# Attention and two MLPs on one core: another order of the second MLP's work on ScalarE and VectorE

**Profile.** The page is one execution under the profiler, slowest core; times in us unless marked ns, Lnnn a source line. Parts: engine busy times, 40 slices in busy tenths (PEclk is TensorE's granted clock), DMA queues, the critical chain, the costliest instruction groups (busy, mean ns, idle before and its releaser), DMA issues.

```text
span 677.5 us, 12208 instructions
## 1 busy us (share of the span) xinstructions
PE 652.7 (96%) x4692; PEld 622.9 (92%) x4692; DVE 488.1 (72%) x966; ACT 358.6 (53%) x627; POOL 278.6 (41%) x227
## 2 busy tenths in 40 slices
PE   6899999999999998999999999999899999999997
PEld 5698888888898888999999999999899999999996
DVE  3798989998898983783433343335888888888886
ACT  3587878878797885431211122334544454445443
POOL 3878878787887457990000004774200000000000
PEclk8799999999999999999999999999899999999999
DMA  8656474635545003550000001332000010001001
GB/s 243 199 158 136 137 181 120 166 89 159 125 144 136 1 2 125 170 178 26 1 1 0 1 1 63 124 125 94 0 1 1 1 47 0 2 1 48 0 1 47
DMA packets 17626, 51.77 MB, mean 76 GB/s; under 512 B 2208, under 2 KB 3744, under 8 KB 17568
## 3 DMA queue, kind: packets, MB, share of 16 engines
q1 hardware_dynamic: 17568, 51.00, 26.3%
HBM read 32.11 MB, written 2.36 MB: 51 GB/s over the span
## 4 chain that ended last, share of the span: by engine, by line
PE 85%; DVE 6%; DMA 3%; POOL 2%; ACT 1%; issue 1%; SPq 1%; ACTq 0%; DVEq 0%
PE ps L778 28%; PE ps L805 28%; PE ps L723 12%; PE ps L751 11%; PE ps L736 5%; DVE prob L566 3%; DMA q_st<-q_raw 2%; DMA q_raw<-in_q_dram 1%; SPq L253 1%; DVE numer L634 1%; DMA w_raw<-in_w_dram 0%; POOL w_st L367 0%; POOL q_raw L322 0%; POOL prob L353 0%; DVE pT_lo L571 0%
## 5 line engine op out<-in xcount | busy, mean ns | idle before, releaser
L805 PE MATMUL ps<-g_hi,w_st 128*128 128x384 f32 x768 | 212.4, 337 | 6.7 <-DVE x_lo L662 2.8
L778 PE MATMUL ps<-x_hi,w_st 128*128 128x384 f32 x768 | 212.9, 338 | 0.0
L805 PEld LDWEIGHTS ps<-g_hi,w_st 128*128 128x128 f32 x768 | 141.0, 189 | 8.6 <-issue 3.1
L367 POOL TENSOR_TENSOR w_st<-w_raw,w_st 128x512 fp32r<-128x512 f32 x64 | 90.3, 1440 | 134.5 <-ACT w_st L455 134.5
L778 PEld LDWEIGHTS ps<-x_hi,w_st 128*128 128x128 f32 x768 | 140.7, 188 | 0.0
L778 PE MATMUL ps<-x_lo,w_st 128*128 128x384 f32 x384 | 129.9, 338 | 0.0
L805 PE MATMUL ps<-g_lo,w_st 128*128 128x384 f32 x384 | 129.2, 337 | 0.0
L566 DVE TENSOR_SCALAR_CACHE_REDUCE prob<-ps 128x1152 f32<-128x1152 f32 x72 | 97.6, 1356 | 22.9 <-PE ps L723 22.1
L723 PE MATMUL ps<-k_st,q_st 128*128 128x384 f32 x480 | 101.5, 350 | 11.2 <-DVE prob L566 7.8
L353 POOL TENSOR_SCALAR prob<-prob,recip 128x1152 f32<-128x1152 f32 x72 | 88.8, 1233 | 54.0 <-DVE recip L582 53.8
L571 DVE TENSOR_TENSOR pT_lo<-ps,pT_hi 128x640 fp32r<-128x640 f32 (+1 forms) x144 | 106.3, 751 | 2.6 <-ACT pT_hi L433 2.0
(11 more groups left out here) (56 smaller groups left out, 702.5 us busy)
## 6 DMA issues: line engine op xcount, KB each, us to landing
w_raw<-in_w_dram SPq DMA_DIRECT2D x32, 512.0 KB, 3.2
q_st<-q_raw SPq DMA_DIRECT2D x28, 288.0 KB, 4.8
v_raw<-in_v_dram SPq DMA_DIRECT2D x16, 288.0 KB, 4.9
q_raw<-in_q_dram SPq DMA_DIRECT2D x7, 576.0 KB, 4.5
k_raw<-in_k_dram SPq DMA_DIRECT2D x7, 576.0 KB, 6.2
k_st<-k_hi SPq DMA_DIRECT2D x14, 288.0 KB, 3.2
k_st<-k_raw SPq DMA_DIRECT2D x14, 288.0 KB, 4.0
out_dram<-y_out SPq DMA_DIRECT2D x12, 192.0 KB, 2.0
```

Source lines behind the costliest of these rows:

```text
L367: pool.tensor_tensor(w_slot(1, u % NF, c.start, c.stop), w_raw[:, u % NR, c], w_slot(0, u % NF, c.start, c.stop).bitcast(F32), ALU.subtract)\
L778: last = pe.matmul(up_bank(u), w_slot(a, ft, kt * P, kt * P + P), (x_hi, x_lo)[b][:, kt, tokens(bk)], start=(kt == 0 and n == 0), stop=(kt ...
L805: last = pe.matmul(down_bank(dt), w_slot(a, ft, DM + dt * P, DM + dt * P + P), (g_hi, g_lo)[b][:, u % NG, :], start=(ft == 0 and n == 0), ...
```

**Timings so far.**

| what | value |
|---|---|
| time, median of 3 runs | 678.39 us (676.33 to 678.95) |
| profiled execution, its own time | 679.3 us |
| its span in the profile | 677.5 us |
| TensorE busy (PE) | 652.7 us, 96% of the span |
| VectorE busy (DVE) | 488.1 us, 72% |
| ScalarE busy (ACT) | 358.6 us, 53% |
| GpSimd busy (POOL) | 278.6 us, 41% |
| chain that ended last | PE 85%, DVE 6%, DMA 3%, POOL 2% |

**Reference program.**

```python
def _moe_ref(x, w_in, w_out):
    h = x @ w_in
    g = np.maximum(0.01 * h, h)
    return (g @ w_out).astype(np.float32)

def _moe2_ref(x, w_in, w_out):
    h = x @ w_in
    sp = np.where(h > 20.0, h, np.log1p(np.exp(np.minimum(h, 20.0))))
    g = h * np.tanh(sp)
    return (g @ w_out).astype(np.float32)
```

**Modification.** In the second MLP, VectorE's loop puts the gate of unit s-1 ahead of the numerator of unit s, where the numerator stood first. On both engines the first MLP's blocks (`ended < NB`) are read out ahead of the guess and the gate of the same step; the second MLP's blocks stay at the end of it. On ScalarE the high parts of the last two units move by one step: that of unit 94 stands ahead of the last guess, that of unit 95 in the step behind it.

```diff
--- before.py
+++ after.py
@@ -521,17 +521,24 @@
                     slope(s)
                 elif s < UNITS:
                     expo_of_hidden(s)
-                if NM <= s - 2 < UNITS:
+                if NM <= s - 2 < UNITS - 2:
                     hi_of_mish(s - 2)
+                ended = (s - LAG) // NF if s >= LAG and (s - LAG) % NF == NF - 1 else None
+                if ended is not None and ended < NB:
+                    y_of_block(ended)
+                if s == UNITS - 1:
+                    hi_of_mish(s - 1)
                 if NM <= s < UNITS:
                     guess(s)
+                if s == UNITS:
+                    hi_of_mish(s - 1)
                 if EARLY <= s + EARLY < NF:
                     split_w_hi(s + EARLY)
                 done = s - LAG - 1 - (NB - 1) * NF
                 if 0 <= done < NF:
                     split_w_hi(NF + done)
-                if s >= LAG and (s - LAG) % NF == NF - 1:
-                    y_of_block((s - LAG) // NF)
+                if ended is not None and ended >= NB:
+                    y_of_block(ended)
 
         @block.vector
         def _(dve):
@@ -669,16 +676,19 @@
                         dve.tensor_copy(y_out[:, dt, tokens(bk)], down_bank(dt)).then_inc(y_dve, 1)
 
             for s in range(UNITS + LAG):
+                ended = (s - LAG) // NF if s >= LAG and (s - LAG) % NF == NF - 1 else None
                 if s < NM:
                     split_leaky(s)
-                elif s < UNITS:
-                    numerator(s)
                 if NM <= s - 2 < UNITS:
                     lo_of_mish(s - 2)
+                if ended is not None and ended < NB:
+                    y_of_block(ended)
                 if NM <= s - 1 < UNITS:
                     mish_gate(s - 1)
-                if s >= LAG and (s - LAG) % NF == NF - 1:
-                    y_of_block((s - LAG) // NF)
+                if NM <= s < UNITS:
+                    numerator(s)
+                if ended is not None and ended >= NB:
+                    y_of_block(ended)
 
         @block.tensor
         def _(pe):
```

**Estimate beforehand.** The prediction took TensorE to bound the second MLP before the change, and ScalarE and VectorE taking turns after it. It summed 678.4 + 69 (turn-taking) + 3 (read-outs), less about 1, to 750 us, range 738 to 790 us.

**Outcome.** New time over old: 1.1105, so slower.

The changed kernel takes 752.19 us (median of 5 runs, 752.13 to 753.9) against 678.0 us for the kernel before (5 runs beside it). The ratio over all these runs is 1.1105, 95% interval 1.1084 to 1.1127. The profiled execution took 752.73 us, its span is 750.9 us, 73.4 us above that of before.

A forecast was written before the change was run, and what follows sets the result against it.

The forecast's parts named there:

- A unit costs the sum of both engines' work, 3.67 + 2.07 = 5.74 us: Second MLP: VectorE's 3.67 us and ScalarE's 2.07 us stop overlapping, so a unit takes 5.74 us against 4.20.
- About 45 units, 69 us: Second MLP's down projection: TensorE waits for the low part, about 1.54 us on some 45 units, 69 us.
- the sum: The whole kernel's forecast time: 678.4 + 69 + 3, less about 1, giving 750 us.
- The second MLP's two read-outs, about 3 us: Two outputs of the second layer, read out on ScalarE inside the loop, add about 3 us.
- The boundary can win 4.6 us, and the next unit gives most back: Layer boundary: early read-out could win about 4.6 us of TensorE's idle and slow matmuls; the next unit returns most.
- The reordered last two units shorten nothing: End of the second MLP: moving high parts gains nothing, since gate(95) still waits for guess(95).
- If the idle pulled the clock down, the time would be up to 835 us: Second MLP: with every unit at the boundary's slow pace, about 7.7 us for 24 matmuls, the total is about 835 us.

**Why the prediction was right.**

The forecast was 750 us, between 738 and 790 us, and the time is 752.19 us. The main cause is that, with the gate ahead of the numerator, ScalarE and VectorE take turns instead of overlapping: a unit of the second MLP (384 tokens by 128 hidden elements) takes 5.68 us instead of 4.20 us. The two engines are tied in a ring: ScalarE's guess, the next exp of hidden values and the high part, then VectorE's low part, gate and next numerator, which the next guess waits for. (The down projection multiplies each value as a rounded high part and the low part that is left.) The reordering of VectorE alone, with nothing else changed, gave 5.69 us a unit and 755.62 us (one run); the rest of the change without it gave 680.07 us.

- *A unit costs the sum of both engines' work, 3.67 + 2.07 = 5.74 us.* Right, and 5.68 us was measured. The sum came from idle times of the kernel before: what an engine does not idle in a period of 4.20 us is what it needs in one turn. That the two turns follow each other came from the order of the loops alone. ScalarE can't start the high part of a unit before the guess in front of it in its queue, and VectorE can't start the numerator which the next guess needs before the low part that waits for that high part. The Trainium skill, "PSUM — Partial Sum Buffer", section "Engine vs sequencer instructions", states that the queues of ScalarE and VectorE are strictly first in, first out. The trace agrees: the guess that the gate needs was done at 643.75 us, and VectorE still stood idle until 644.56 us for the high part that a low part ahead of the gate was waiting for.
- *About 45 units, 69 us.* Measured 68.0 us, and partly by luck: 42 units at 1.483 us made 62.3 us. Units 50 and 51, the third and fourth of the second MLP, made another 5.75 us, as casts of weights stand in the same turn; the sum had not priced them.
- *The second MLP's two read-outs, about 3 us.* Mis-sized, at about 4 us: 1.52 us in the unit of each read-out, and 0.69 and 0.23 us in the unit behind it. TensorE waited 5.97 us the first time; most of that was hidden, since TensorE needs 4.20 us for a unit of 5.68 and catches up.
- *The boundary can win 4.6 us, and the next unit gives most back.* Right, but all of it was given back. TensorE finished the down projection of unit 48, the second MLP's first, at 474.56 us against 480.70 before. Without the 1.34 us by which this trace led before the second MLP began, that is 4.80 us won. By the low part of unit 49 the changed kernel had lost 1.74 us on the same count, where the sum had about 1 us won. With VectorE's numerator back in front, too, the wait of 2.83 us mostly moved on by a unit, where it was 2.58 us.
- *The reordered last two units shorten nothing.* Wrong in a small way. With the gate in front they do: from the low part of unit 93 to that of unit 95 it was 7.81 us with the moved high parts and 8.69 us without (6.76 us in the kernel before). With the numerator in front the same move cost 0.6 us. Both are too small to be told from the scatter of the totals.
- *If the idle pulled the clock down, the time would be up to 835 us.* It did not: over 67 us of such units TensorE was busy for 52.95 us and its granted clock was 1.00.

With the gate left in front and ScalarE's rounding moved ahead of the guess by one unit, the kernel took 691.76 us at 4.44 us a unit. So 60 of the 74 us come from the high part and the low part being in the ring, and not from the gate's place as such. The 14.2 us that are left come with the gate in front, which leaves a ring of guess, gate and numerator of 4.44 us: what ScalarE and VectorE hand each other back and forth in a unit has to be shorter than TensorE's 4.20 us.

**What to carry to other kernels.**

Where two engines with fixed orders feed each other in both directions, write down the ring: from an operation, through each wait and each place in a queue, back to the same operation of the next unit. Its length is a lower bound for the unit's time, however idle both engines look; here, over 67 us of units at 5.68 us, VectorE was busy for 42.32 us (63%) and ScalarE for 21.86 us (33%) while they set the pace. A wait that a read-out causes is often only moved to the next consumer: follow the engine that does the read-out for one unit more before the gain is counted. And count a gain between two traces from a point up to which both kernels do the same, for here one trace was 1.34 us ahead there.

**What the runs showed of the hardware.**

TensorE kept its full clock through regular short gaps, and lost it after single longer ones. The windows of the changed kernel, ordinary units and then the first read-out of the second MLP:

```profile
500.00:567.00 67.00, 52.95 (x284) 49.35 (x285) 42.32 (x84) 21.86 (x46) 0.00 (x0) 1.00 0.00 1
567.00:573.80 6.80, 0.88 (x5) 0.55 (x4) 3.53 (x7) 3.00 (x8) 0.00 (x0) 0.95 0.00 0
573.80:582.00 8.20, 8.14 (x31) 8.18 (x32) 3.53 (x7) 3.87 (x9) 0.00 (x0) 0.62 0.27 96
```

With about 1.2 us of idle in each 5.68 us the granted clock is 1.00, the 2.4 GHz level. After the wait of 5.97 us it is 0.62 on average, a stretch that holds both levels, and twelve matmuls of the down projection took 4.18 us where they take about 2.1. In the kernel before, the wait of 2.83 us at the layer boundary was enough: the granted clock was 0.64 from 476 to 480 us, and the twelve matmuls behind it took 3.88 us.

VectorE's operations lengthen beside GpSimd's: the gate's first operation took 1.63 us at 480.21 us, while GpSimd subtracted weights from 478.61 us on, and 0.55 us with GpSimd idle. The Trainium skill, "SBUF — State Buffer", section "SBUF: two separate sides", states that VectorE and GpSimd share a pair of ports which one of them holds for a whole instruction, and that a VectorE operation with two inputs in SBUF contends for it with a GpSimd operation that reads SBUF. The trace agrees: the operation that took 1.63 us has two such inputs, and the gate's last one, which reads one input from TensorE's output bank, took its usual 0.56 us at 465.56 us, while GpSimd subtracted from 463.78 us on for 2.90 us. Which port it is, no run here shows.
